# VectorE instead of GpSimd subtracts out the low parts of the second network's weights

**Profile.** How to read it: one execution, slowest core, us unless ns; L and a number is a source line. 1 busy time by engine, 2 the same in 40 slices (tenths; PEclk the granted TensorE clock), 3 DMA queues, 4 the chain that set the end, 5 groups by cost and what they waited for, 6 DMA issues and landing times.

```text
span 1567.4 us, 18577 instructions
## 1 busy us (share of the span) xinstructions
PE 1487.9 (95%) x6928; PEld 1202.3 (77%) x6928; DVE 891.3 (57%) x1371; ACT 634.0 (40%) x1159; POOL 327.5 (21%) x294
## 2 busy tenths in 40 slices
PE   4899999999999999999978999999999999999998
PEld 2677777777777777778867788888888888888887
DVE  4474456635574466632348765666566665666565
ACT  3443244433553244422234444434344343444443
POOL 3770055203450055230844200000000000000000
PEclk8899999999999999999989999999999999999999
DMA  3532033212322033050434020202002020201000
GB/s 78 138 101 81 11 94 116 60 58 61 121 62 81 1 106 109 27 171 12 158 111 134 14 81 1 81 1 81 1 7 75 1 81 1 81 0 55 0 28 14
DMA packets 88889, 97.67 MB, mean 62 GB/s; under 512 B 40928, under 2 KB 81888, under 8 KB 85728
## 3 DMA queue, kind: packets, MB, share of 16 engines
q1 hardware_dynamic: 88800, 96.49, 19.6%
HBM read 69.73 MB, written 26.74 MB: 62 GB/s over the span
## 4 chain that ended last, share of the span: by engine, by line
PE 73%; DVE 15%; ACT 4%; issue 4%; POOL 2%; DMA 1%; SPq 0%; DVEq 0%; ACTq 0%; POOLq 0%
PE bank L26 24%; PE bank L27 23%; PE bank L28 23%; DVE sw_even L921 3%; DVE sw_odd L921 2%; DVE gs L1012 2%; DVE abl L932 2%; DVE ab L927 1%; ACT abh L713 1%; PE bank L488 1%; DVE gs L1010 1%; DVE gs L1006 1%; ACT sw_even L695 1%; PE bank L455 1%; ACT h L782 1%
## 5 line engine op out<-in xcount | busy, mean ns | idle before, releaser
L798 ACT CAST gh<-gs 128x512 fp32r<-128x512 f32 (+1 forms) x144 | 86.0, 598 | 324.6 <-DVE gs L1012 324.6
L26 PE MATMUL bank<-abh,wo 128*128 128x512 f32 (+1 forms) x432 | 172.8, 400 | 7.4 <-DVE y L939 7.3
L27 PE MATMUL bank<-abl,wo 128*128 128x512 f32 (+1 forms) x432 | 165.6, 383 | 0.0
L28 PE MATMUL bank<-abh,wo 128*128 128x512 f32 (+1 forms) x432 | 165.5, 383 | 0.0
L927 DVE TENSOR_TENSOR ab<-ab,bank 128x512 f32<-128x512 f32 (+1 forms) x108 | 71.0, 658 | 151.4 <-PE bank L28 142.8
L996 DVE TENSOR_TENSOR gl<-gs,gh 128x512 fp32r<-128x512 f32 (+1 forms) x144 | 97.1, 674 | 98.5 <-ACT gh L798 98.3
L1003 DVE TENSOR_SCALAR mask<-gs 128x512 uint8<-128x512 f32 (+1 forms) x144 | 59.5, 413 | 158.7 <-ACT gs L785 158.7
L372 POOL TENSOR_TENSOR wt<-w_stage,wt 128x512 fp32r<-128x512 f32 x108 | 143.2, 1326 | 8.6
L706 ACT COPY ab<-bank 128x512 f32<-128x512 f32 (+1 forms) x108 | 60.7, 562 | 199.5 <-PE bank L28 195.2
L26 PE MATMUL bank<-w2b,gh 128*128 128x512 f32 x340 | 133.2, 392 | 5.4 <-DVE gl L996 5.4
L713 ACT CAST abh<-ab 128x512 fp32r<-128x512 f32 (+1 forms) x108 | 64.5, 597 | 178.4 <-DVE ab L927 178.4
(11 more groups left out here) (111 smaller groups left out, 3280.0 us busy)
## 6 DMA issues: line engine op xcount, KB each, us to landing
x<-y SPq DMA_DIRECT2D x8, 2048.0 KB, 7.4
xs<-x SPq DMA_DIRECT2D x8, 2048.0 KB, 9.3
w_stage<-in_moe_w_a_dram SPq DMA_DIRECT2D x120, 128.0 KB, 2.1
w_stage<-in_moe_w_b_dram SPq DMA_DIRECT2D x120, 128.0 KB, 2.3
x_sb<-in_x_dram SPq DMA_DIRECT2D x32, 256.0 KB, 4.5
out_dram<-y SPq DMA_DIRECT2D x8, 1024.0 KB, 4.8
v_stage<-in_moe_w_in_dram SPq DMA_DIRECT2D x16, 256.0 KB, 2.9
v_stage<-in_moe_w_out_dram SPq DMA_DIRECT2D x16, 256.0 KB, 3.2
```

What stands on the lines that cost most here:

```text
L26: pe.matmul(out, w_hi, m_hi, start=first, stop=False)
L27: pe.matmul(out, w_hi, m_lo, start=False, stop=False)
L28: return pe.matmul(out, w_lo, m_hi, start=False, stop=last)
L798: act.copy(gh[m % 3][:, 0:width], gs[m % 2][:, 0:width]).then_inc(g_high, 1)
```

**Starting point.**

| what | value |
|---|---|
| time, median of 3 runs (range) | 1566.56 us (1566.0 to 1569.78) |
| the profiled execution: its own time, its span | 1569.24 us, 1567.4 us |
| busy over the span: TensorE (PE), VectorE (DVE), ScalarE (ACT), GpSimd (POOL) | 1487.9, 891.3, 634.0, 327.5 us |
| L396, GpSimd's 16 subtractions (low parts of w2a and w2b) | first at 767.2, last at 875.6 us, median 2.4 us (w2a) and 2.8 us (w2b) |
| L730, ScalarE's 16 casts before them | first at 755.2, last at 874.4 us, 1.05 us each |
| L1012, mean of one, 804 to 892 us and behind 890 us | 1947 ns, 692 ns |
| TensorE busy, 890 to 960 us | 70.00 of 70 us |

**Computes.**

```python
# x [8,8,512,64], state [8,8,32,64]: attention in both directions gives 4608 rows of 512
scores = (x @ state^T) / 8;  xread = softmax(scores) @ state
scores2 = (state @ x^T) / 8; sread = softmax(scores2) @ x
x = concat([xread, sread], axis=2) -> [4608, 512]
x = (x @ w_a) * (x @ w_b) @ w_out        # first network, d_ff 1536
h = x @ w_in                             # second network, d_ff 2048
out = (h - tanh(h)) @ w_out2
```

**Change tried.** The 16 subtractions leave GpSimd's program. VectorE gets the same instruction: slices 0 to 4 in block 8 at the end of steps 3, 5, 7, 9 and 11, where ScalarE casts them, and slices 5 to 15 in steps 0 to 10 of the second network, behind the four operations of the step. Loads, casts, semaphores and their counts stay as they are.

```diff
@@ gpsimd
-            def low_w2(f):
-                t, c = w2(f)
-                pool.wait_ge(v_high, f + 1)
-                pool.tensor_tensor(t[:, c, 1, :], v_stage[:, f % 2, :], plain(t[:, c, 0, :]),
-                                   ALU.subtract).then_inc(v_ready, 1)
-
-            f = 0
             while j < len(staged):
                 split_staged(j)
                 j += 1
-                if staged[j - 1][1] in (GROUPS * TILES + 15, GROUPS * TILES + 19):
-                    low_w2(f)
-                    f += 1
-            for f in range(f, F2):
-                low_w2(f)
@@ vector
+            def low_w2(f):
+                t, c = w2(f)
+                dve.wait_ge(v_high, f + 1)
+                dve.tensor_tensor(t[:, c, 1, :], v_stage[:, f % 2, :], plain(t[:, c, 0, :]),
+                                  ALU.subtract).then_inc(v_ready, 1)
+
@@ first network, end of step f of block blk
                     if f == 10 and blk == B - 1:
                         low_tail()
+                    if blk == B and f >= 2 and f % 2 == 1:
+                        low_w2(f // 2 - 1)
@@ second network, step m
                 if m == 0:
                     low_y1(B)
+                if m < F2 - 5:
+                    low_w2(m + 5)
                 if m >= F2 + 1 and (m - 1) % F2 == 0:
                     copy_y2((m - 1) // F2 - 1)
```

**Effect.** The kernel now needs 0.54% less time.

| what | value |
|---|---|
| time before, beside it | 1567.96 us (4 runs, 1566.0 to 1569.78) |
| time after | 1560.09 us (4 runs, 1557.41 to 1560.53) |
| ratio, 95% interval | 0.9946 [0.9928, 0.9965] |
| the profiled execution after: its own time, its span | 1560.53 us, 1558.7 us |
| busy over the span: TensorE, VectorE, ScalarE, GpSimd | 1485.9, 887.0, 635.8, 288.8 us |

The change is faster by 0.54%, or 7.9 us between the medians.

A forecast was written before the change was run, and what follows sets the result against it. TensorE was taken to wait for GpSimd's tiles in block 8, then for a store and load and stretched VectorE operations in the second network; 6.3 + 1 + 2 = 9.3 us, so 1566.6 - 9.3 = 1557.3 us, range 1553.5 to 1562.

The forecast's parts named there:

- 6.3 us of TensorE's idle time would go: Start of second network: VectorE operations stretched beside GpSimd subtractions leave TensorE idle 6.3 of 74 us; all of it goes.
- My own figures of a step, 6.5 against 5.4 us: Second network's first steps: VectorE's chain takes about 6.5 us, TensorE's 24 matmuls about 5.4; the change brings 6.5 to 4.6.
- About 1 us at the first low part behind the long gap: Start of second network: this low part was stretched to 2.4 us; with the new subtraction ahead, about 1 us is won.
- The gap of 9.4 us behind a store and a load: Start of second network: TensorE idle 9.4 of 10 us behind a store and slice 5's load; stays, their order being unchanged.
- 2 us in block 8, where GpSimd is freed of five subtractions: Block 8: two GpSimd subtractions of 2.4 us between tiles go; TensorE regains perhaps 2 of 4.4 us waiting.
- VectorE's holding up of GpSimd: Block 8: VectorE's five new operations hold GpSimd up in turn, one reason for perhaps 2 of 4.4 us.
- The way to the slower side: Block 8: five late VectorE subtractions hold back multiplies, 12.5 us against 7.3 won, giving 1571.8 us; slower by over 0.3%: 0.04.

The follow-up runs named there:

- the run with the wide copies: The changed kernel with 40 extra GpSimd copies of 128x1024 on an own tile in steps 20 to 59 of the second network: 1556.94 us (one run).

**Why the prediction was right, and where its terms were off.**

The forecast was 1557.3 us, 9.3 us under the kernel before, in a range of 1553.5 to 1562. Measured were 1560.09 us beside 1567.96, ratio 0.9946 [0.9928, 0.9965], and in a repetition 1556.7 us beside 1566.22, ratio 0.9936 [0.9923, 0.995]. By the ratios that is 8.5 and 10.0 us.

**The main cause.** While GpSimd subtracts, a VectorE operation that reads two operands from SBUF waits for its end. Each of GpSimd's eleven subtractions in the second network (2.35 to 2.83 us) held one VectorE operation, ten of them one of 0.69 or 0.74 us for about 2.04 us, in a loop through VectorE and ScalarE that had less than that to spare. Behind the last subtraction the loop ran free and took 4.46 us (starts of the same operation at 882.72, 887.18 and 891.64 us), and 4.46 + 2.04 is the 6.5 us that a held step took, where TensorE's matmuls need 5.44. With the subtraction on VectorE it costs 1.22 us there and holds nothing. In the profiles, fourteen steps of the second network took 84.94 us before (822.81 to 907.75 us, starts of their output matmuls) and 76.16 us after (822.82 to 898.98 us). That is 8.8 us, and the spans differ by 8.7 (1567.4 and 1558.7 us). That the two agree is chance: in this pair of profiles the changed kernel began block 8 (the last of the first network) 2.0 us earlier, took 2.4 us longer in it, had a gap shorter by 1.1 us behind it and lost 0.7 us again to the lower clock, which adds up to nothing. The runs bear the 8.8 us out: with only slices 5 to 15 moved, those of the second network, the kernel took 1558.08 us beside 1567.3 (ratio 0.9938); with only slices 0 to 4 moved, those of block 8, 1566.34 us (ratio 0.9997 [0.9988, 1.0006]). Extra GpSimd subtractions on a tile of their own stretched VectorE's operation from 0.69 to 1.30 us, so it is the engines and not the shared data.

The Trainium skill states this in "SBUF — State Buffer", section "SBUF: two separate sides": GpSimd and VectorE share a pair of ports under a lock held for a whole instruction, for VectorE's operations with two SBUF inputs among others, and the second comer "fully blocks". The traces agree: VectorE's held operation of 128x512 ends about 0.55 us after GpSimd's, and four low parts that read PSUM and one SBUF tile took 1.41 us beside a GpSimd subtraction of 2.53 us, as without one.

**6.3 us of TensorE's idle time would go: right in kind, too small.** I took the idle time between rows for the loss. The busy time of 74 us fell short by 6.3 us, but the steps lost 8.8 us. A matmul's row lasts 0.39 us where the next starts 0.23 us later, so the last one in front of each gap hides 0.16 us of it, and the first one behind it lasts 0.50 us: an idle time of 0.78 us between rows stood for a step longer by 1.07 us. Weight loads err the other way: in front of the second output's first load they had waited 19.7 us in all before, 10.0 of them the first gap, which leaves 9.7 us. My own figures of a step, 6.5 against 5.4 us, times the eight steps that were longer, give 8.8 us.

**About 1 us at the first low part behind the long gap: right.** From the last low part of y1 to the first output matmul it was 11.21 us before and 10.07 after. TensorE begins again at the lower clock (a matmul every 0.43 us), and how long that lasts varied, 4.0 us before and 5.6 us after in the first pair of profiles, so that 0.7 us of it were given back in this pair. The gap of 9.4 us behind a store and a load stayed, as the sum had it.

**2 us in block 8, where GpSimd is freed of five subtractions: too much, and hidden by the clock.** At equal clock the block shortened from 59.65 us to 58.54 and 58.87, so by 0.8 to 1.1 us. TensorE's waits for tiles fell from 4.4 to 2.7 us, and a wait of 1.2 to 1.8 us for VectorE came in: slice 2 arrives late, and with its subtraction on VectorE the next multiply stands behind it. I had named VectorE's holding up of GpSimd as the reason to expect less than all, and it shows: a cast that takes 0.61 us took 1.60 us beside the subtraction of slice 0. In the first profile block 8 was even 2.4 us longer, which was two stretches of 3.4 us at 1.2 GHz (granted clock 0.51). I suspected that the new gap of 2.3 us on TensorE caused them. That theory fell: in a repetition of the changed kernel the gap was there and the clock stayed up, and in two profiles with slices 0 and 1 on GpSimd the gap was 1.3 us, as before, and the clock fell. With slices 0 and 1 on VectorE and 2 to 4 on GpSimd the wait for slice 2 is gone and in its one profile at full clock the block took 57.65 us, 2.0 us less than before.

**The sum.** The terms were 6.3, 1 and 2 us, and the traces show 8.8, 1.1 and 0.8 to 1.1 us at equal clock, together 10.7 to 11.0. The first is too small and the last too large, and halved stretches of the clock took back some of the total: that 9.3 us lies so near the measured 8.5 and 10.0 is in part luck. The mechanism itself was right.

**The way to the slower side** (five late subtractions cost 12.5 us in block 8) did not come about. The new wait is one of 1.2 to 1.8 us, since VectorE otherwise waits for TensorE in that block for up to 4.7 us at a time and has room for a subtraction.

What stays open: whether the new waits make halved stretches in block 8 more frequent (five of seven profiles with VectorE doing all five slices, one of four with GpSimd), and so whether moving the first five slices is worth anything in the end: moved alone they gained nothing that can be told from noise (ratio 0.9997 [0.9988, 1.0006]).

**What to carry to other kernels.**

An elementwise operation on GpSimd is not free for a VectorE that reads two operands from SBUF; ask what it holds up, and look for operations that have two durations (0.69 and 2.73 us here) with the second only beside GpSimd. Such a hold costs time only where the loop it lies in has less slack than the hold: 1.21 us a step cost nothing behind 900 us, and 2.04 us a step cost 1.07 us a step in front of it, where the loop had 5.44 - 4.46 = 0.98 us to spare. Measure a loss between starts of equal steps, not by idle time. Read the queue's program order as well: issuing two loads in front of a store that waits, not behind it, was worth as much as the change (1558.62 against 1567.86 us). Together with slices 5 to 15 on VectorE it gave 1548.96 us, and with slices 0 and 1 there too 1546.31 us.

**What the runs showed of the hardware that was not expected.**

- The held VectorE operation of 128x512 ended about 0.55 us after the GpSimd operation's end, whether that was a subtraction of 1.29, 1.89 or 2.82 us or a copy of 1.04 us. A held subtraction of 128x256 (0.42 us alone) ended 0.28 us after it and one of 128x1024 (1.22 us alone) 1.08 us after it: the operation waits and then does all but 0.14 us of its own work. The wait lies inside its busy time. A copy, with one input, holds as a subtraction does.
- What is held depends on the operands. VectorE's product a*b, from PSUM and SBUF, kept 0.42 us beside GpSimd subtractions in block 8 (at 760.68 us in the changed kernel), and an operation of two SBUF operands kept 0.69 us beside a GpSimd memset, which reads nothing (the run with the wide copies):

```profile
797.89 1.05 POOL L399 MEMSET pad<- 128x1024 f32 x1 [12.78 <-PE bank L28]
798.09 0.69 DVE L1011 SCALAR_TENSOR_TENSOR gs<-gs,h 128x512 f32<-128x512 f32 x1
```

- A GpSimd subtraction of 128x1024 took 1.89 us in place on one tile and 2.35 to 2.8 us on the weights (the latter partly held by VectorE in turn).
- In one and the same kernel TensorE's granted clock halved for 3.4 us at some places of the program in one execution and not in another, behind gaps of 1.3 to 2.3 us. One such stretch made block 8 longer by 1.1 to 1.8 us, as much as the effects under study there.
